# A threshold search of seven steps in place of eight, with wider comparisons in the last two

**Trace summary.** The page is one execution under the profiler, slowest core; times in us unless marked ns, Lnnn a source line. Parts: engine busy times, 40 slices in busy tenths (PEclk is TensorE's granted clock), DMA queues, the critical chain, the costliest instruction groups (busy, mean ns, idle before and its releaser), DMA issues.

```text
span 870.3 us, 19394 instructions
## 1 busy us (share of the span) xinstructions
PE 835.6 (96%) x7100; PEld 781.2 (90%) x7100; DVE 554.0 (64%) x1286; ACT 320.9 (37%) x654; POOL 263.0 (30%) x267
## 2 busy tenths in 40 slices
PE   6999998879999999999999999999999999999995
PEld 6888885559999999999999999999999999999995
DVE  7799985687586659566866686568657752642210
ACT  3354555641226122613261335133512442262332
POOL 6655440020125113501350244024302531251233
PEclk8799999998999999999999999999999999999998
DMA  5777646050023002300230023002301220230000
GB/s 170 210 213 221 195 143 238 4 171 2 2 73 101 27 0 73 109 18 0 75 122 2 0 81 118 0 4 90 105 0 31 86 82 1 74 100 28 2 1 27
DMA packets 28302, 65.18 MB, mean 75 GB/s; under 512 B 5216, under 2 KB 11360, under 8 KB 28256
## 3 DMA queue, kind: packets, MB, share of 16 engines
q1 hardware_dynamic: 25184, 55.12, 20.2%
q0 software_dynamic: 3072, 9.44, 3.4%
HBM read 55.10 MB, written 9.44 MB: 74 GB/s over the span
## 4 chain that ended last, share of the span: by engine, by line
PE 85%; DVE 9%; issue 2%; SPq 1%; ACT 1%; POOL 1%; DMA 0%; DVEq 0%; ACTq 0%
PE bank L1089 16%; PE bank L1090 14%; PE bank L1091 14%; PE bank L1175 7%; PE bank L1176 7%; PE bank L1177 7%; PE bank L1051 4%; DVE hot L881 4%; PE bank L1197 2%; PE bank L991 2%; PE bank L1009 2%; PE bank L1029 2%; PE bank L974 1%; PE bank L967 1%; PE bank L1212 1%
## 5 line engine op out<-in xcount | busy, mean ns | idle before, releaser
L501 POOL TENSOR_TENSOR h_lo<-sq_h,h_hi 128x384 fp32r<-128x384 f32 x128 | 140.3, 1096 | 442.2 <-ACT h_hi L632 442.2
L911 DVE SCALAR_TENSOR_TENSOR sq_h<-bank,relu_h 128x384 f32<-128x384 f32 x128 | 71.2, 556 | 117.4 <-ACT relu_h L627 111.5
L1089 PE MATMUL bank<-x_hi,wi_hi 128*128 128x384 f32 x384 | 132.0, 344 | 0.4 <-DVE x_lo L905 0.4
L632 ACT CAST h_hi<-sq_h 128x384 fp32r<-128x384 f32 x128 | 65.7, 513 | 179.0 <-DVE sq_h L911 173.0
L1175 PE MATMUL bank<-wo_hi,h_hi 128*128 128x384 f32 x384 | 131.1, 341 | 0.0
L1090 PE MATMUL bank<-x_lo,wi_hi 128*128 128x384 f32 x384 | 128.7, 335 | 0.0
L1176 PE MATMUL bank<-wo_lo,h_hi 128*128 128x384 f32 x384 | 128.7, 335 | 0.0
L1091 PE MATMUL bank<-x_hi,wi_lo 128*128 128x384 f32 x384 | 128.6, 335 | 0.0
L1177 PE MATMUL bank<-wo_hi,h_lo 128*128 128x384 f32 x384 | 128.6, 335 | 0.0
L619 ACT ACTIVATE h_hi<-bank 128x384 fp32r<-128x384 f32 x64 | 31.4, 491 | 156.9 <-PE bank L1091 156.9
L627 ACT ACTIVATE relu_h<-bank 128x384 f32<-128x384 f32 x128 | 62.5, 489 | 67.4 <-PE bank L1091 66.2
(11 more groups left out here) (177 smaller groups left out, 1603.3 us busy)
## 6 DMA issues: line engine op xcount, KB each, us to landing
raw<-in_w SPq DMA_DIRECT2D x48, 512.0 KB, 4.1
a_sb<-in_alpha SPq DMA_DIRECT2D x48, 96.8 KB, 2.6
k_sb<-in_k SPq DMA_DIRECT2D x48, 96.0 KB, 2.4
q_sb<-in_q SPq DMA_DIRECT2D x48, 96.0 KB, 2.6
v_sb<-in_v SPq DMA_DIRECT2D x24, 192.0 KB, 3.3
x_rows<-x_row SPq DMA_DIRECT2D x24, 192.0 KB, 3.0
staged<-in_w_out SPq DMA_DIRECT2D x6, 512.0 KB, 9.1
raw<-in_w_in SPq DMA_DIRECT2D x3, 512.0 KB, 7.0
```

Of the source, the lines that this page charges most:

```text
L501: gp.tensor_tensor(h_lo[:, (FB1 + m) % NB, :], sq_h[:, m % 2, :], h_hi[:, (FB1 + m) % NB, :].bitcast(fp32), ALU.subtract).then_inc(s_sqlo, 1)
L632: sc.copy(h_hi[:, (FB1 + m) % NB, :], sq_h[:, m % 2, :]).then_inc(s_sqhi, 1)
L911: V.scalar_tensor_tensor(sq_h[:, m % 2, :], h_ps[(DB + FB1 + m) % NB][:, 0:CAP], 0.0, relu_h[:, m % 2, :], ALU.max, ALU.mult).then_inc(s_f ...
L1089: T.matmul(ps, w_hi, m_hi_, start=start, stop=False)
```

**Timings so far.**

- time, median of 3: 867.01 us (866.5 to 867.13)
- profiled execution, time and span: 871.98 us, 870.3 us
- TensorE busy: 835.6 us, 96%
- VectorE busy: 554.0 us, 64%
- GpSimd busy: 263.0 us, 30%
- chain that ended last: PE 85%, DVE 9%, issue 2%
- DVE L911, square of the second layer: x128, 556 ns each
- POOL L501, low part of the square: x128, 1096 ns each
- PE waits, 275 to 840 us: L1054 for `hot` 5.0 us in 6; L1089 for `x_lo` 0.4 us in 2

**Reference program.**

```python
# attention: gated linear recurrence per head, then all heads side by side -> x [3072, 384]
state = alpha[:, :, t, :, None] * state + np.einsum('bhd,bhe->bhde', k[:, :, t], v[:, :, t])
y[:, :, t] = np.einsum('bhd,bhde->bhe', q[:, :, t], state)
# greedy routing: all (token, expert) logits from highest to lowest, 8 experts, 384 tokens each
for idx in np.argsort(-(x @ w_gate).flatten()):
    tok, e = idx // E, idx % E
    if assigned[tok] >= 0 or counts[e] >= cap:
        continue
    assigned[tok] = e
    counts[e] += 1
# per expert, then a shared layer
out[mask] = np.maximum(x[mask] @ w1[e], 0.0) @ w2[e]
final = np.maximum(out @ w_in, 0.0) ** 2 @ w_out
```

**Change tried.** From round 1 on the low part of the key is searched in three steps of 63, 127 and 127 candidates. A comparison with 127 candidates is made in two duties, 16 tiles right after the reply and 8 tiles three places later. The step at thirds (48, 53) and the two behind it give way to steps at (51, 53) and (64, 66). What follows the search is placed from its end. The semaphore counts follow.

```diff
+    WIDE = 3
+    GAPS_NEXT = GAPS[:HALF_STEPS] + [float(E * 2 ** 14), float(E * 2 ** 7), float(E)]
+    CANDS_NEXT = CANDS[:HALF_STEPS] + [63, 127, 127]
+    NJ = max(CANDS_NEXT)
+    OVER = sorted({*CANDS, *CANDS_NEXT})
...
-    for t, (count_at, reply_at) in enumerate(((2, 4), (11, 13), (20, 22), (29, 31), (38, 40), (48, 53), (59, 61), (67, 69))):
+    for t, (count_at, reply_at) in enumerate(((2, 4), (11, 13), (20, 22), (29, 31), (38, 40), (51, 53), (64, 66))):
...
+    DUTIES += [(at + 3.4, "rest of comparison", h // 2 + 1) for at, h in SERVE.items() if h % 2 and h // 2 + 1 in (5, 6)]
...
+        def steps_of(r):
+
+            if isinstance(r, int) and r == 0:
+                return GAPS, CANDS, 0
+            return GAPS_NEXT, CANDS_NEXT, STEPS - HALF_STEPS
...
-            def compare(t):
-
-                val, cands = (m_hi, m_val)[t // HALF_STEPS], CANDS[t]
-                for tiles, signal in ((slice(0, FIRST), s_part), (slice(FIRST, NT), s_dve)):
+            def compare(r, t, parts=(0, 1)):
+
+                val, cands = (m_hi, m_val)[t // HALF_STEPS], steps_of(r)[1][t]
+                for part in parts:
+                    tiles, signal = ((slice(0, FIRST), s_part), (slice(FIRST, NT), s_dve))[part]
...
-                    if t % HALF_STEPS < HALF_STEPS - 1:
-                        compare(t + 1)
+                    if t % HALF_STEPS < HALF_STEPS - 1 and t < last_step:
+                        compare(r, t + 1, (0, 1) if steps_of(r)[1][t + 1] < 127 else (0,))
...
+                    elif duty == "rest of comparison" and not last_round(r + 1):
+                        compare(r + 1, n, (1,))
...
-                    last = T.matmul(route_ps[:, 0:E], gap_of[:, t:t + 1].to_broadcast([P, P]), meets[:], start=True, stop=True)
+                    gap = t + steps_of(r)[2] * (t >= HALF_STEPS)
+                    last = T.matmul(route_ps[:, 0:E], gap_of[:, gap:gap + 1].to_broadcast([P, P]), meets[:], start=True, stop=True)
```

More of the change, by code:

```diff
@@ L61, in gla_greedy_moe_ffn_kernel @@
     CANDS = [J_HI - 1] * HALF_STEPS + [J_LO - 1] * HALF_STEPS
-    NJ = max(CANDS)
     STEPS = 2 * HALF_STEPS
+    WIDE = 3
[3 more added lines that the diff above has]
+    OVER = sorted({*CANDS, *CANDS_NEXT})
     TOP = float(2 ** 24)
@@ L147, in gla_greedy_moe_ffn_kernel @@
         cand = sb("cand", [P, NJ], fp32)
-        gap_of = sb("gap_of", [P, STEPS], bf16)
-        over = sb("over", [P, 2], fp32)
+        gap_of = sb("gap_of", [P, STEPS + WIDE], bf16)
+        over = sb("over", [P, len(OVER)], fp32)
         rise = sb("rise", [P, 1], fp32)
@@ L296, in hand_no @@
         def hand_no(r, h):
+            if isinstance(r, int) and r == 0:
+                return h
+            first = r * (HANDS - 2) + 2
             if last_round(r):
-                return r * HANDS + h - 2 * STEPS
-            return r * HANDS + h
+                return first + h - 2 * STEPS
+            return first + (h if h < 2 * STEPS - 2 else h - 2)
+        def steps_of(r):
+            if isinstance(r, int) and r == 0:
+                return GAPS, CANDS, 0
+            return GAPS_NEXT, CANDS_NEXT, STEPS - HALF_STEPS
         def last_round(r):
@@ L452, in search_constants @@
                             allow_small_or_imprecise_dtypes=True).then_inc(s_cst, 1)
-                for t in range(STEPS):
-                    gp.memset(gap_of[:, t:t + 1], GAPS[t]).then_inc(s_cst, 1)
+                for t, gap in enumerate(GAPS + GAPS_NEXT[HALF_STEPS:]):
+                    gp.memset(gap_of[:, t:t + 1], gap).then_inc(s_cst, 1)
             def scale_q(b, c):
@@ L729, in _ @@
                 if b == B - 1:
-                    dve.wait_ge(s_cst, CST0 + 26)
+                    dve.wait_ge(s_cst, CST0 + 26 + WIDE)
                     V.memset(given[:], 0.0)
-                    for half in range(2):
-                        V.tensor_scalar(over[:, half:half + 1], part_no[:], float(CANDS[half * HALF_STEPS]), -TOP, ALU.is_ge, ALU.mult)
+                    for n, cands in enumerate(OVER):
+                        V.tensor_scalar(over[:, n:n + 1], part_no[:], float(cands), -TOP, ALU.is_ge, ALU.mult)
                     V.memset(room[:], float(CAP)).then_inc(s_own, 1)
@@ L769, in then, with candidates @@
                 ins.then_inc(s_own, 1)
[L770 to L775, removed]
+                if isinstance(r, int) and r == 0:
+                    need(dve, s_own, OWN0 + own[0])
+                else:
+                    need(dve, s_own, r * (OWN - 2) + 2 + OWN0 + own[0])
+            def candidates(r, t):
+                half, gap, cands = t // HALF_STEPS, steps_of(r)[0][t], steps_of(r)[1][t]
+                return V.tensor_scalar(cand[:, 0:cands], cand_no[:, 0:cands], gap, base[:, half:half + 1],
                                        ALU.mult, ALU.add)
-            def compare(t):
-                val, cands = (m_hi, m_val)[t // HALF_STEPS], CANDS[t]
-                for tiles, signal in ((slice(0, FIRST), s_part), (slice(FIRST, NT), s_dve)):
+            def compare(r, t, parts=(0, 1)):
+                val, cands = (m_hi, m_val)[t // HALF_STEPS], steps_of(r)[1][t]
+                for part in parts:
+                    tiles, signal = ((slice(0, FIRST), s_part), (slice(FIRST, NT), s_dve))[part]
                     n = tiles.stop - tiles.start
@@ L791, in first_count @@
             def first_count(r):
-                then(r, candidates(0))
-                compare(0)
+                then(r, candidates(r, 0))
+                compare(r, 0)
             def open_round(r):
@@ L818, in answer @@
                 t = h // 2
+                last_step = len(steps_of(r)[1]) - 1
                 if h < 2 * STEPS and h % 2 == 0:
                     half = t // HALF_STEPS
-                    V.scalar_tensor_tensor(meets[:], count_ps[:, 0:E], over[:, half:half + 1], room[:],
+                    n = OVER.index(steps_of(r)[1][t])
+                    V.scalar_tensor_tensor(meets[:], count_ps[:, 0:E], over[:, n:n + 1], room[:],
                                            ALU.add, ALU.is_ge).then_inc(s_dve, 1)
-                    if t < STEPS - 1:
-                        candidates(t + 1)
+                    if t < last_step:
+                        candidates(r, t + 1)
                 elif h < 2 * STEPS:
@@ L837, in answer @@
                         then(r, V.tensor_tensor(m_val[:], m_val[:], m_above[:], ALU.add))
-                        compare(t + 1)
-                    elif t == STEPS - 1:
+                        compare(r, t + 1)
+                    elif t == last_step:
                         take(r, m_val, base[:, 1:2])
@@ L874, in answer @@
                     then(r, V.tensor_tensor(key_hi[:], key_hi[:], per_token(taken, E), ALU.add))
-                    assert last_round(r) or own[0] == OWN, own
+                    assert last_round(r) or own[0] == (OWN if isinstance(r, int) and r == 0 else OWN - 2), own
             def one_hot(part):
```

**After the run.** About level: a run takes 0.4% more time than it did.

Over 20 executions each, the changed kernel takes 871.46 us in the median and the kernel before 867.64 us; the ratio is 1.004, 95% interval 1.0028 to 1.0053. It is slower by some 3.5 us.

What follows compares the result with a forecast made beforehand. TensorE was taken to set the pace in the expert rounds. Per round -0.84 + 1.05 + 0.55 - 1.0 = -0.24 us, six times -1.4 us, plus some 0.3 us from round 7, gave -1.7 us: 865.3 us, range 862.0 to 869.5 us.

Steps and rivals of the forecast that it cites:

- a search step less on TensorE: Search rounds 1 to 6: dropping one step's count matmuls, refilling and reply saves TensorE 0.84 us a round, 5.0 us in all.
- wait for x_lo at the border of the two layers: Where the second layer waits for x_lo: count moved from 48 to 51 and VectorE later, costing about 1.05 us a round.
- wait for the square's low part, second down2 block: Second wider comparison, stretched by GpSimd's work, makes the square behind it late for the second down2 block: estimated 0.55 us.
- wait for the one-hot matrices: At the slot count: search ending three places earlier removes most of a 0.89 us wait, gaining 1.0 us a round.
- the two causes that were named: At x_lo: the moved count leaves about 0.45 us of wait and reload; VectorE's wider comparison starts x_lo some 0.6 us late.
- round 7: Outside the six search rounds: some 0.3 us gained from its one-hot wait.
- The way to the other side: One-hot wait stays because VectorE's chain shifts with the search, two stalls as sized: 871.5 us; slower by over 0.2%, chance 0.27.

**Why the prediction was wrong.**

**The main cause.** Forecast was a small gain, from 867.0 to 865.3 us (range 862.0 to 869.5 us); measured were 871.46 us beside 867.64 us for the kernel before. The kernel became slower because the last two comparisons of the search became four times as wide on VectorE (3,048 elements a partition in place of 744), and TensorE, which sets the pace, now waits for what stands behind them. With the same seven steps at the same places and 63 candidates in place of 127 in the last two, the kernel took 860.92 us, 0.9912 of the time before (0.9884 to 0.994), where the changed kernel took 1.004 of it. A round went from 85.11 us before to 85.82 us with the change and to 84.08 us with the narrower comparisons.

**The sum, forecast and measured, us a round.** `x_lo` is the part of the second layer's input that VectorE makes at the border of the two layers; the square's low part is made by GpSimd, and TensorE needs it for the second layer's down blocks (down2); the one-hot matrices are those from which the token numbers are made. The measured terms are read from TensorE's starts in one round, the step in the kernel with 63 candidates.

| term | forecast | measured |
|---|---|---|
| a search step less on TensorE | -0.84 | -0.91 |
| wait for x_lo at the border of the two layers | +1.05 | +1.03 |
| wait for the square's low part, second down2 block | +0.55 | +1.13 |
| wait for the one-hot matrices | -1.0 | -1.02 |
| wait for the square's low part, ninth down2 block | none | +0.52 |
| sum | -0.24 | +0.75 (mean of five rounds +0.71) |

**What held.** The step, the wait for x_lo and the one-hot wait came out within 0.07 us. The wait for x_lo has the two causes that were named: with only the count moved from place 48 to 51 in the kernel before, a round lost 0.43 us, because the count had filled that wait; the other 0.6 us is VectorE, which had 1.8 us idle there before and now goes from the comparison (2.34 and 1.28 us) straight to x_lo. The one-hot wait, 0.89 us before, is gone from every round, and in round 7, which has no search, that is the whole change: 77.60 us against 78.21 us, 0.61 us where 0.3 us was forecast. With the tail of the round put back the wait was 0.62 us, so most of the gain is the shift of the tail; what took the other 0.27 us was not tried.

**The term that was mis-sized.** The second wide comparison was forecast to delay the square behind its first part, 0.55 us for TensorE. It cost 1.13 us. The square's low part is made by a GpSimd instruction, the conversion, of 1.01 us; with the second part of the comparison running on VectorE it took 1.31 us. So some 0.3 us of the 1.13 us is that the second part delays the same block as well, through GpSimd, a term that the forecast did not have; by subtraction the other 0.8 us, an estimate, is the late square itself, sized at 0.55 us. With the parts swapped (8 tiles first, 16 behind the square) the square came 1.06 us sooner and the conversion took 2.37 us, ending 0.84 us after the comparison, so TensorE waited the same 0.85 us and the time stayed at 871.30 us: what the square gained, the hold took back. With the 16 tiles moved behind the next square the conversion took 1.01 us and its wait was gone, but the count then waited 1.1 us for those tiles. The forecast had used the contention one way only, GpSimd stretching VectorE (1.91 us for 1.13 us); here it worked both ways, and whoever started second paid: 2.37 and 2.48 us for a 1.01 us conversion that began inside a comparison, and 1.98 us for a 1.27 us comparison that began after a conversion. The Trainium skill says this in "SBUF — State Buffer", section "SBUF: two separate sides": of a VectorE instruction with two inputs from SBUF and a GpSimd instruction that reads SBUF, the one that starts first has the shared ports for its whole length and the other is blocked. The trace agrees with it in those three numbers.

**The term that was missing.** Moving the tail of the round three places forward was counted as a gain alone. It also moved the whole opening of the next round ahead of the square of the ninth down2 block, and that round's first comparison right behind the square. In the trace of the changed kernel, VectorE there:

```profile
425.60 0.56 DVE L931 SCALAR_TENSOR_TENSOR sq_h<-bank,relu_h 128x384 f32<-128x384 f32 x1 [0.19 <-DVE base L822]
...
426.36 2.62 DVE L804 TENSOR_TENSOR hot<-m_hi,cand 128x1008 bf16<-128x1008 f32 x2
```

and GpSimd beside it:

```profile
426.96 1.48 POOL L515 TENSOR_TENSOR h_lo<-sq_h,h_hi 128x384 fp32r<-128x384 f32 x1 [3.81 <-ACT h_hi L646]
```

The square of that block came out at 426.16, after the opening of the next round (its reductions and products ran from 423.48 on), and the comparison behind it held the conversion to 1.48 us; TensorE waited 0.23 us, and the round lost 0.52 us there. With the tail put back at its old places the square stood inside the opening, its conversion took 1.11 us and this wait went, but the one-hot wait came back at 0.6 us, and a round was 0.3 us longer than with the change (86.12 us): the shift is a small net gain, not the cause of the loss.

**The way to the other side** that the prediction named, a one-hot wait that stays, gave 871.5 us, the time that was measured, but by luck, for a reason that did not happen: that wait went. The loss came from the two terms above. The range ended at 869.5 us because it took the forecast terms to be surer than a reading from one trace made them, above all the queue behind VectorE, of which only the first delay had been followed.

**Where the bound lies.** Between the reply of a search step (place 53) and the count of the next (place 64) TensorE needs 5.8 us where it does not wait. VectorE has to make 3,048 elements of comparison (1.27 and 2.33 us undisturbed), two squares of 0.56 us and the small steps, and GpSimd's instructions take their time out of the same stretch (0.7 us where one came first). Either order of the two parts left a wait of 0.85 us, and the later second part one of 1.1 us; the narrower comparisons left none.

**To carry to other kernels.**

Before trading a step on the busy engine for width on an idle one, lay the new work into the queue of that engine at the exact places and follow each result that stands behind it, down to the engine that sets the pace; 64% busy on average says nothing about the 5.8 us between two hands. Look also at what the removed work was filling: a count that cost about 0.7 us stood in a wait of which 0.43 us came back when it was moved. Where two engines can hold one another, reckon the delay in both directions, and expect that reordering inside the stretch moves the wait and does not remove it.

**What the hardware showed that was not expected.**

That GpSimd is held by VectorE's comparisons as firmly as the other way round: a conversion of 1.01 us became 1.31, 2.37 and 2.48 us, and in all three cases ended 0.84 or 0.85 us after the comparison, as if nearly all of its 1.01 us ran only then. The comparisons here have a bf16 result and two fp32 inputs from SBUF.
